# Scores by 64-row matmuls, the gated stage in expert order with a final scatter, and another wait ahead of each expert tile

## The diff under test

- Scores: `KTz`, K beside zeros, becomes `KT`; each head's scores are a matmul of its 64 rows, even heads in one bank and odd heads in another. The four products of K and V come ahead of the wait for the masked scores.
- The expert stage writes its rows without gaps in expert order; 24 indirect stores put each token's gate and number into `meta` in that order. The gated stage reads its chunks by direct loads, and the outputs are scattered by the token's number. The first chunk is loaded, and its norm worked out, in the course of expert tiles 16 to 23. The last chunk prepares no other.
- SyncE waits for each tile's weights and then gives TensorE the sign. The first 24 tiles have no test whether they exist.

```diff
-            for first, end in ((0, GU_FIRST), (GU_FIRST, GU_FIRST + GU_SLICES), (GU_FIRST + GU_SLICES, NT)):
+            edges = sorted({0, GU_FIRST, GU_FIRST + GU_SLICES, NT, *also, *(j + 1 for j in also)})
+            for first, end in zip(edges, edges[1:]):
                 with eng.Fori(first, end) as j:
-                    body(j, j - GU_FIRST if first == GU_FIRST else None)
+                    body(j, j - GU_FIRST if GU_FIRST <= first < GU_FIRST + GU_SLICES else None)
+                    if first in also:
+                        also[first]()
...
-            sp.dma_start(y_sorted[NT * P:ST * P, :].rearrange("(t p) d -> p t d", p=P),
-                         zeros[:, :].unsqueeze(1).to_broadcast([P, ST - NT, DM])).then_inc(s_zero, 16)
...
-            expert_tiles(sp, tile)
+                e = sp.value_load(te_i[0:1, bass.ds(j, 1)], min_val=0, max_val=E)
+                wait_alone(sp, s_we, e + 1)
+                sp.sem_inc(s_go, 1)
+
+            def load_chunk(c):
+                sp.dma_start(YG[:, :, :], y_sorted[bass.ds(c * GT, GT), :].rearrange("(b p) d -> p b d", p=P))\
+                  .then_inc(s_yg, 16)
+
+            def first_chunk():
+
+                sp.wait_ge(s_ys, 16 * (B + E) + 16)
+                sp.wait_ge(s_gate, 1)
+                load_chunk(0)
+                sp.dma_start(G_bc[:, :], rms_g.partition_broadcast(P)).then_inc(s_gb, 16)
+                sp.wait_ge(s_meta, 16 * NT)
+                sp.dma_start(meta_s[:, :, :], meta.rearrange("(t p) k -> p t k", p=P)).then_inc(s_md, 16)
+
+            expert_tiles(sp, tile, {B + E + 4: first_chunk})
 
             total = all_tiles(sp)
             wait_alone(sp, s_ys, 16 * total + 16)
-            wait_alone(sp, s_xl, total + 1)
-            sp.dma_start(G_bc[:, :], rms_g.partition_broadcast(P)).then_inc(s_gb, 16)
-            out_v = out.rearrange("(b c p) d -> b c p d", b=B, p=P)
-            with sp.Fori(0, CH) as c:
-                for b in range(B):
-                    wait_alone(sp, s_ob, B * c + b + 2)
-                    sp.dma_start(out_v[b, bass.ds(c, 1), :, :].rearrange("a p d -> p (a d)"),
-                                 Ob[:, b % 2, :]).then_inc(s_out[b % 2], 16)
-            for i in range(2):
-                sp.wait_ge(s_out[i], 16 * NT // 2 + 16)
+            with sp.Fori(1, CH) as c:
+                wait_alone(sp, s_yn, B * c)
+                load_chunk(c)
 
...
+            pool.iota(mt[:, :, 1:2].rearrange("p (c b) a -> p c (b a)", b=B), [[P, CH], [S, B]], base=0,
+                      channel_multiplier=1, allow_small_or_imprecise_dtypes=True)
...
+            for t in range(NT):
+                pool.indirect_dma_start(
+                    out=meta, out_offset=bass.IndirectOffsetOnAxis(ap=comp_u[:, t:t + 1], axis=0),
+                    in_=mt[:, t, :], in_offset=None).then_inc(s_meta, 16)
...
-            total = all_tiles(pool)
-            wait_alone(pool, s_ys, 16 * total + 16)
-            wait_alone(pool, s_xl, total + 1)
-
-            def gather(c):
-                for b in range(B):
-                    g = (B * c + b) % NT
-                    pool.indirect_dma_start(
-                        out=YG[:, c % 2, b, :], out_offset=None, in_=y_sorted,
-                        in_offset=bass.IndirectOffsetOnAxis(ap=yslot_u[:, g:g + 1], axis=0))\
-                        .then_inc(s_gi[c % 2], 16)
...
+            pool.wait_ge(s_tok, 1)
+            for t in range(NT):
+                pool.wait_ge(s_ob, t + 2)
                 pool.indirect_dma_start(
-                    out=YG[:, 0, b, :], out_offset=None, in_=y_sorted,
-                    in_offset=bass.IndirectOffsetOnAxis(ap=yslot_u[:, b:b + 1], axis=0))\
-                    .then_inc(s_g0[b], 16)
-            gather(1)
-            gathered(1)
-            for c in range(2, CH + 1):
-                pool.wait_ge(s_yn, B * (c - 1))
-                gather(c)
-                gathered(c)
+                    out=out, out_offset=bass.IndirectOffsetOnAxis(ap=tok_u[:, t:t + 1], axis=0),
+                    in_=Ob[:, t % 2, :], in_offset=None).then_inc(s_out[t % 2], 16)
+                if t > 0:
+                    pool.wait_ge(s_out[(t - 1) % 2], 16 * ((t - 1) // 2) + 16)
+                    pool.sem_inc(s_free, 1)
+            for i in range(2):
+                pool.wait_ge(s_out[i], 16 * NT // 2)
...
-                for hh in range(2):
-                    rows = slice(hh * HS, (hh + 1) * HS)
-                    ins = act.copy(KTz[rows, :, hh, :], cut(bank[0], PAIRS, P)[rows, :, :])
-                ins.then_inc(s_kt, 1)
+                act.copy(KT[:, :, :], cut(bank[0], PAIRS, P)).then_inc(s_kt, 1)
...
+                row = act.value_load(crow_i[0:1, bass.ds(j, 1)], min_val=0, max_val=NT * P)
                 wait_alone(act, s_yo, j + 2)
-                act.dma_start(y_sorted[bass.ds(j * P, P), :], y_out[:, :]).then_inc(s_ys, 16)
-
-            act.wait_ge(s_zero, 16)
-            expert_tiles(act, tile)
+                act.dma_start(y_sorted[bass.ds(row, P), :], y_out[:, :]).then_inc(s_ys, 16)
...
-            act.activation(junk1[:, :], gate[:, 0:1], ACT.Sqrt)
+                act.copy(XFH[:, :, b * P:(b + 1) * P], cut(bank[of], DC, P)).then_inc(s_fh, 1)
+
+
+            def first_squares():
+                act.wait_ge(s_yg, 16)
+                for b in range(B):
+                    squares(0, b)
+
+            act.wait_ge(s_crow, 1)
+            expert_tiles(act, tile, {NT - 3: first_squares, NT - 2: lambda: roots(0)})
+            act.wait_ge(s_we, E)
             for b in range(B):
-                act.wait_ge(s_g0[b], 16)
-                squares(0, b)
-            roots(0)
-            for b in range(B):
-                high_rows(0, b)
-            with act.Fori(0, CH) as c:
+                high_rows(0, b, FIRST_BANK[b])
+
+            def chunk(c, more):
                 for f in range(FC2):
                     act.wait_ge(s_g, FC2 * c + f + 1)
...
-                    if f == 1:
-                        act.wait_ge(s_yg, c + 1)
+                    if f == 1 and more:
+                        wait_alone(act, s_yg, 16 * c + 32)
                         for b in range(B):
                             squares(c + 1, b)
-                    if f == 4:
+                    if f == 4 and more:
                         roots(c + 1)
                 for b in range(B):
-                    high_rows(c + 1, b)
+                    if more:
+                        high_rows(c + 1, b, 6 + b % 2)
                     act.wait_ge(s_o, B * c + b + 1)
-                    act.wait_ge(s_out[b % 2], 16 * (2 * c + b // 2) + 16)
+                    act.wait_ge(s_free, B * c + b + 1)
                     act.copy(Ob[:, b % 2, :], bank[4 + b % 2][:, 0:DM]).then_inc(s_ob, 1)
+
+            with act.Fori(0, CH - 1) as c:
+                chunk(c, True)
+            with act.Fori(CH - 1, CH) as c:
+                chunk(c, False)
 
 
...
+            link(dve.scalar_tensor_tensor(vecc[0:1, :], ntl[0:1, :], -float(P), cnt8[0:1, :],
+                                          ALU.mult, ALU.add))
+            link(dve.tensor_tensor(past2[0:1, :, :], past[0:1, :, :],
+                                   vecc[0:1, :].unsqueeze(1).to_broadcast([1, ST, E]), ALU.mult))
+            link(dve.tensor_reduce(xf[0:1, :], past2[0:1, :, :], AX.X, ALU.add))
+            link(dve.scalar_tensor_tensor(xf[0:1, :], io_t[0:1, :], float(P), xf[0:1, :],
+                                          ALU.mult, ALU.add))
+            dve.tensor_copy(crow_i[0:1, :], xf[0:1, :]).then_inc(s_crow, 1)
 
             by_tile = lambda t: t[:, :].unsqueeze(2).to_broadcast([P, NT, E])
             dve.wait_ge(s_lg, NT + 2)
...
+            link(dve.tensor_tensor_scan(ci[:, :], ones[:, 0:E], cnt8[:, :], 0.0, ALU.mult, ALU.add))
+            link(dve.tensor_tensor(ci[:, :], ci[:, :], cnt8[:, :], ALU.subtract))
+            link(dve.tensor_tensor(vec8[:, :], ereg[:, :], ci[:, :], ALU.subtract))
...
-            dve.tensor_copy(yslot_u[:, :], mx[:, :])
+            dve.tensor_copy(comp_u[:, :], mx[:, :])
...
-            dve.memset(gate[:, NT:NT + B], 1.0)
-            dve.reciprocal(gate[:, 0:NT], se[:, :]).then_inc(s_gate, 1)
+            dve.reciprocal(mt[:, :, 0:1], se[:, :].unsqueeze(2)).then_inc(s_gate, 1)
...
-            dve.wait_ge(s_gb, 16)
-            rows(0, factors(0))
+            started = []
+
+            def first_factors():
+                dve.wait_ge(s_md, 16)
+                dve.tensor_copy(tok_u[:, :].unsqueeze(2), meta_s[:, :, 1:2]).then_inc(s_tok, 1)
+                link(dve.tensor_copy(gate[:, :].unsqueeze(2), meta_s[:, :, 0:1]))
+                started.append(factors(0))
+
+            def first_rows():
+                dve.wait_ge(s_gb, 16)
+                rows(0, started[0])
+
+            expert_tiles(dve, tile, {NT - 2: first_factors, NT - 1: first_rows})
...
-                low_rows(0, b)
+                low_rows(0, b, FIRST_BANK[b])
...
```

(135 more changed lines are left out.)

62 lines of the change are left out of this document (26 added, 36 removed).

## What the kernel has to compute

```python
for t in range(S):                                   # attention; B, H, S, D = 4, 8, 768, 48
    cur = np.einsum('bhd,bhe->bhde', u[None] * kt, vt)
    y[:, :, t] = np.einsum('bhd,bhde->bhe', rt, state + cur)
    state = w[None, :, :, None] * state + np.einsum('bhd,bhe->bhde', kt, vt)
...
expert_idx = np.argmax(logits, axis=1)               # x: 3072 x 384, w1: 8 x 384 x 1024
for e in range(E):
    mask = expert_idx == e
    h = np.maximum(x[mask] @ w1[e], 0.0)
    out[mask] = gate_w[mask, None] * (h @ w2[e])
...
rms = np.sqrt(np.mean(x * x, axis=-1, keepdims=True) + 1e-06)
xn = x / rms * rms_g
g = xn @ w_gate                                      # 384 x 1536
silu = g * (1.0 / (1.0 + np.exp(-g)))
return (silu * (xn @ w_val) @ w_out).astype(np.float32)
```

## Where the time went without the edit

| | us |
|---|---|
| median of three runs | 964.39 |
| the profiled execution, its own time | 963.97 |
| its span in the profile | 962.3 |
| TensorE busy (matmuls) | 921.1, 96% |
| VectorE busy | 473.7, 49% |
| ScalarE busy | 297.5, 31% |
| GpSimd busy | 309.7, 32% |

### Profiler output for the unedited kernel

The page is one execution under the profiler, slowest core; times in us unless marked ns, Lnnn a source line. Parts: engine busy times, 40 slices in busy tenths (PEclk is TensorE's granted clock), DMA queues, the critical chain, the costliest instruction groups (busy, mean ns, idle before and its releaser), DMA issues.

```text
span 962.3 us, 15704 instructions
## 1 busy us (share of the span) xinstructions
PE 921.1 (96%) x5314; PEld 826.9 (86%) x5315; DVE 473.7 (49%) x917; ACT 297.5 (31%) x601; POOL 309.7 (32%) x260
## 2 busy tenths in 40 slices
PE   6999999949999999999959999999999999999998
PEld 6899999947888888888848898898899899889888
DVE  7578898863455545443333613622631631541450
ACT  1233443412232323232233314313423422422421
POOL 6367777740438627366640100100100000000000
PEclk9799999968999999999969999999999999999999
DMA  8256444436637717456630100100100010000000
GB/s 318 97 177 215 150 138 160 139 140 230 215 107 281 272 52 278 172 193 229 213 90 26 33 17 16 33 16 16 28 16 21 8 33 25 0 4 28 0 0 33
DMA packets 42151, 101.51 MB, mean 105 GB/s; under 512 B 4552, under 2 KB 24304, under 8 KB 42128
## 3 DMA queue, kind: packets, MB, share of 16 engines
q0 software_dynamic: 19408, 56.83, 17.0%
q1 hardware_dynamic: 18256, 38.29, 11.8%
q10 hardware_dynamic: 4464, 6.10, 1.8%
HBM read 83.31 MB, written 17.89 MB: 105 GB/s over the span
## 4 chain that ended last, share of the span: by engine, by line
PE 88%; DVE 5%; DMA 3%; issue 2%; POOL 1%; SPq 0%; ACT 0%; DVEq 0%; POOLq 0%; ACTq 0%
PE bank L979 19%; PE bank L981 19%; PE bank L980 19%; PE bank L1109 12%; PE bank L1077 3%; PE bank L1051 3%; PE bank L1116 3%; PE bank L1072 2%; PE bank L1074 2%; PE bank L1091 1%; PE bank L1020 1%; PE bank L1157 1%; DMA W_raw<-in_moe_w 1%; PE bank L1005 1%; PE bank L1013 1%
## 5 line engine op out<-in xcount | busy, mean ns | idle before, releaser
L979 PE MATMUL bank<-XFH,GU_high 128*128 128x512 f32 x432 | 168.9, 391 | 1.2 <-DVE XFL L941 1.2
L980 PE MATMUL bank<-XFL,GU_high 128*128 128x512 f32 x432 | 168.9, 391 | 0.0
L981 PE MATMUL bank<-XFH,GU_low 128*128 128x512 f32 x432 | 168.8, 391 | 0.0
L957 DVE TENSOR_TENSOR tt<-bank,hf 128x512 f32<-128x512 f32 x72 | 49.7, 691 | 142.5 <-ACT hf L641 142.5
L523 POOL DMA_INDIRECT YG<-y_sorted,yslot_u x24 | 23.2, 967 | 254.4 <-DVE Yn L934 248.6
L979 PE MATMUL bank<-WOH,HTH 128*128 128x384 f32 x288 | 98.5, 342 | 0.0
L979 PEld LDWEIGHTS bank<-XFH,GU_high 128*128 128x128 f32 x432 | 81.6, 189 | 18.5 <-DVE XFL L941 1.6
L981 PE MATMUL bank<-WOH,HTL 128*128 128x384 f32 x288 | 96.6, 335 | 0.0
L980 PE MATMUL bank<-WOL,HTH 128*128 128x384 f32 x288 | 96.3, 334 | 0.0
L981 PEld LDWEIGHTS bank<-XFH,GU_low 128*128 128x128 f32 x432 | 81.5, 189 | 17.1
L980 PEld LDWEIGHTS bank<-XFL,GU_high 128*128 128x128 f32 x432 | 81.5, 189 | 16.8
(11 more groups left out here) (200 smaller groups left out, 1829.6 us busy)
## 6 DMA issues: line engine op xcount, KB each, us to landing
tok<-in_rkv SPq DMA_DIRECT2D x26, 576.0 KB, 3.9
W_raw<-in_moe_w POOLq DMA_DIRECT2D x12, 768.0 KB, 11.8
W_high<-in_moe_w POOLq DMA_DIRECT2D x12, 768.0 KB, 12.8
Rt<-in_r_t SPq DMA_DIRECT2D x26, 256.0 KB, 4.2
W_raw<-in_moe_w POOLq DMA_DIRECT2D x6, 1024.0 KB, 6.7
W_high<-in_moe_w POOLq DMA_DIRECT2D x6, 1024.0 KB, 8.9
xr<-x_sorted SPq DMA_DIRECT2D x28, 192.0 KB, 3.3
y_sorted<-y_out ACTq DMA_DIRECT2D x27, 192.0 KB, 1.9
```

What stands on the lines that cost most here:

```text
L957: dve.tensor_tensor(tt[:, :], bank[f % 2][:, :], hf[:, f % 2, :], ALU.mult)\
L979: pe.matmul(dst, lh, rh, start=first, stop=False)
L980: pe.matmul(dst, lh, rl, start=False, stop=False)
L981: return pe.matmul(dst, ll, rh, start=False, stop=last)
```

## Timing with the edit

The kernel now needs 1.3% less time.

| | before | after |
|---|---|---|
| median, us (20 runs each) | 964.78 | 954.81 |
| lowest to highest, us | 963.22 to 974.62 | 946.97 to 969.09 |
| the profiled execution, its own time, us | 963.97 | 949.55 |
| its span in the profile, us | 962.3 | 947.9 |

The kernel became faster by 1.35%: the ratio is 0.9865, 95% interval 0.9837 to 0.9892. The time now varies from one execution to the next by up to 22 us, and with it the mean granted clock of TensorE, 0.975 at 947.5 us and 0.950 at 969.1 us; the ratio leaves out the executions whose clock was disturbed most, the medians do not. None of the twenty reached the 941 us of the forecast.

A forecast was written before the change was run, and what follows sets the result against it. The prediction took TensorE to limit the attention stage (busy 99.60 of 102 us), with VectorE taking over after the change. Its sum was 964.4 - 9 - 14.5 - 1.5 + 1 = 940.4, say 941 us, range 932 to 951 us.

The forecast's parts named there:

- The gap between the stages: Between last expert tile and gated stage: preparing the first chunk under tiles 16 to 23 saves 14.5 us, leaving about 4.5.
- The attention: Attention stage: overlapping score matmuls relieve TensorE, VectorE takes the limit over; gain 0.35 to 0.4 us an iteration, 9 us.
- The expert stage: Expert tiles: left unchanged, as SyncE's wait and the missing test take little from a TensorE that hardly idles.
- The last chunk: Gated stage: the last chunk no longer prepares a seventh, sparing twelve transposes at about 0.13 us, 1.5 us saved.
- The end: Program's end: the last output goes out by an indirect store on GpSimd, so the tail grows by about 1 us.
- The rival: GpSimd's queue: 24 small scatters hold expert 2's weights back some 28 us, never made up; about 969 us; slower 0.07.

## Review

### Why the prediction was wrong

The forecast was 941 us, in a range from 932 to 951, as the time before and four terms; the median is 954.8 us. The direction was right, the gain too large by 14 us. The main cause of what was measured is the first chunk of the gated stage: its load, squares, factors and rows now run beside the last expert tiles, and the gap between the stages fell from 19.1 to 5.8 us. With the scores as before the change and this preparation moved back behind the tiles the gap was 18.0 instead of 5.7 us and the kernel took 961.1 instead of 951.9 us. These 9.2 us are nearly all of the 10 us that the medians gained.

- **The gap between the stages, forecast 14.5 us.** Right: 13.3 us in the two profiles. What remained was named rightly too, four transposes with the copies and subtractions behind them.
- **The attention, forecast 9 us, measured 1.8 us in the two profiles. This is the step that failed.** Against a profile with the scores put back and all else as changed it is 3.9 us. The prediction said that TensorE was the limit of this stage, that overlapping 64-row matmuls would shed 0.9 to 1.0 us an iteration, and that VectorE would then take the limit over at a gain of 0.35 to 0.4 us. The overlap came: 16 score records take 1.16 instead of 2.02 us. The Trainium skill, on the page "TensorE: Matmul & The Clock Gate", part 3 on packing small matmuls, says that matmuls in different row groups run at the same time; the trace agrees, with these 1.16 us. The limit was misread: over the stage TensorE looked 98% busy, but from the second chunk on two iterations in four already had VectorE's length, 7.26 and 7.24 us between masks, against 6.40 and 6.74 us for the other two. After the change the four take 6.14, 6.21, 7.61 and 7.41 us, 27.37 instead of 27.64 us together; one-hot rows, slots and a subtraction of weights stand in VectorE's queue in the long ones. With VectorE's 1.21 us subtraction replaced by a copy of 0.68 us, the last of the four, 7.23 us at full clock, took 6.70. So only the others could shrink. In the first chunk, where VectorE's work is short, four iterations fell from 26.98 to 24.72 us, 0.57 us each and more than was forecast; from the second chunk on the gain was 0.07 us each.
- **And a falling clock took back the rest, at least in part.** A busy share says nothing of whether the clock will hold. With the shortened scores the granted clock stood at 0.50 (1.2 GHz instead of 2.4) for stretches that differ from run to run, up to 58 us in one profile with TensorE busy all the while, where an iteration took 11.56 instead of 6.14 us. With the scores put back the kernel took 951.9 us, within 951.45 to 955.86, and its ratio to the kernel before, 0.9867, equals that of the whole change, 0.9865: the score part brought up to 4.5 us in its best executions and nothing on the whole. It is not the 64-row form: four 128-row matmuls of the same length spread as much. With four real matmuls an iteration added behind the 64-row scores, five executions lay within 2.3 us at 956.4 us; with eight transposes instead, three of ten stood about 13 us above the rest. What makes the clock fall is not isolated. Between 42 and 192 us it fell eleven times in the profiles of the kernels with shortened scores, each time at most 0.7 us after TensorE had ended a wait of 0.3 to 1.5 us; six transposes in one kind of these waits left the others, and the spread. But not every such wait was followed by a fall: three of 0.71 us in one profile were not, nor were single ones of 0.6 to 1 us in the kernel before and with the scores put back. The six profiles with scores of the old length or with the time filled again show no fall there, and waits of 0.2 to 1.1 us in all, against 4.7 us in that of the changed kernel. Fillers and old scores both give TensorE work and close its waits, so the runs do not tell which of the two keeps the clock. Why it then stays low for 3.4 us in one case and 38 in another stays open as well. So does the start of the attention, where all profiles begin at half clock: nine of eleven leave it by 38 to 41 us, and two, of kernels with shortened scores, at 51 and 85 us.
- **The expert stage, forecast unchanged.** Missed gain: 2.7 us. The tiles follow each other every 9.67 instead of 9.85 us, since TensorE no longer tests for a tile and its expert by itself; with the old loop back the 26 periods took 4.4 us more. That TensorE hardly idles was read from a busy sum, which can't show 0.2 us a tile. About 1.7 us went back where ScalarE's squares and a table load of 1.28 us held up one tile's transposes, and 0.4 us at the third tile, behind a store that took 11.3 us beside the small scatters.
- **The last chunk, forecast 1.5 us.** The gated stage was 0.5 us shorter in the profiles, but it began with 5.9 us at half clock and before the change with 3.8 us, which hides about 1 us. With the scores put back (3.2 us at half clock) it was 1.8 us shorter. The term was right.
- **The end, forecast 1 us more.** It was 3.9 us more. The scatter itself was priced rightly: issued at 941.80, its bytes are through by 944. Then 3.9 us pass in which nothing is seen to run. With the last output alone stored directly by SyncE, the stretch from the last copy to the end fell from 6.9 to 2.8 us. A gather in the middle of the kernel could not show this.
- **The rival, 28 us lost to the small scatters.** It did not come, as GpSimd still had time until the first expert was done. With the scatters moved behind the third expert's weights TensorE waited 13.4 us for the next ones. The mechanism was real, the place decides.

Had the attention been taken as nothing, the end as 4 us more and the tiles as 3 us less, the same sum would have given about 949 us, near the profiled execution's 949.55. The other 5 us to the median are not accounted for one by one: the six executions above 961 us have clocks of 0.948 to 0.952, but those from 952.9 to 954.3 us have 0.966 and 0.967, like the profiled one.

### What to carry to other kernels

A stage average hides which engine ends each iteration: list the distance between the same instruction of successive iterations first, and credit a faster engine only in those that it ends. Preparing the next stage's first block beside the last tiles of the one before takes its serial chain out of the gap, here 12.3 us of it, and 9.2 us off the kernel. When work is taken from TensorE, look at the granted clock, at the waits that open, and at the spread of the times, not at one profile alone. Count what stands behind the last transfer separately from the transfer.

### What the runs showed of the hardware that was not expected

- TensorE ran at half clock for 58 us (0.50 from 27 to 85 us) while it was busy for all of these 58.0 us, and 16 records of 64-row scores took 2.08 us at half clock (1.16 us at full).
- The clock can fall behind a wait of TensorE as short as 0.3 us (wait to 103.4 us, fall at 104.1 us), in an attention stage that was 96% busy (95.91 of 100 us).
- After the last indirect store of GpSimd had moved its bytes, 3.9 us passed until the program's end; after a last store by SyncE it ended 2.8 us after the start of the copy ahead of it, transfer and all.
- One direct store of 192 KB took 11.3 us from issue to landing beside 24 indirect scatters of 8 bytes a row and two weight loads, where the median of 27 was 2.0 us.
